# Nine normalisation operations of each chunk: from GpSimd to VectorE, in the same slots

## The chip, the cores and the metric

The kernel runs on one core of a Trainium2 chip. The metric is the device time of one execution in microseconds (us), as a median over several runs. The engines go by the names of the profile: PE is TensorE (PEld its weight load), DVE is VectorE, ACT is ScalarE, POOL is GpSimd, and SP is SyncE, which issues the DMAs.

## The reference

Three stages follow each other: a gated linear attention over complex decay factors, a weighted sum of four MLPs, and one more MLP. Only the first touches what is changed here. Cut to that:

```python
def _attn_ref(q, k, v, a_re, a_im):            # (4, 8, 768, 48) each
    mag = np.sqrt(a_re * a_re + a_im * a_im)
    scale = np.minimum(mag, 0.999) / (mag + 1e-06)
    a_re_n, a_im_n = (a_re * scale, a_im * scale)
    for t in range(S):                          # state S_re, S_im: 48 x 48 per head
        new_re = ar * S_re - ai * S_im
        new_im = ar * S_im + ai * S_re
        S_re, S_im = (new_re + kv, new_im)      # kv: outer product of k and v at t
        y[:, :, t] = np.einsum('bhd,bhde->bhe', q[:, :, t], S_re)
...
x = _moe_ref(x)      # sum over 4 experts of p[:, e] * (relu(x @ w1[e]) @ w2[e])
x = _moe2_ref(x)     # leaky_relu(x @ w_in) @ w_out
```

The normalisation is the second and third line: the magnitude of each decay factor, the scale, and the scaled factors.

## The kernel before

**Chunks and levels.** The sequence of each of the four batches is cut into six chunks of 128 positions, 24 chunks in all; the eight heads lie as four pairs, so a tile of a chunk is 128 partitions by 512 elements. In a chunk the recurrence is computed in seven levels of doubling length. On each level VectorE multiplies `Q` and `K` with cumulative decay factors `T` (steps p and r: two products each, L658, L659 and L680, L681), adds them up (q and a: L690, L699), ScalarE spreads or copies the result (x and k), TensorE forms the scores from `K` and `qx` (s, L908), and VectorE merges them under a mask into the matrix `A` (m, L709 and L713). At the end TensorE makes the output (y, L949), which ScalarE and VectorE split into a high and a low part in `xt` (L513, L771), and the state is carried on (s on VectorE).

**Blocks and slots.** Three chunks give one block of 384 rows for the MLPs. A block takes 48 slots: 32 for the four experts, 16 for the last MLP. In slot j TensorE multiplies the block with a piece of the first weights into `hps` (mlp_in, L994) and a hidden piece of three slots before with the second weights (mlp_out, L1008). Between them ScalarE takes `hps` to `hid` (high part, L538 or L541) and VectorE makes its low part (step `low`, L855 or L860). A multiplication of slot j waits for the low part of slot j - 2 in the expert slots, since it writes the same half of `hps`. The attention of block g + 1 runs beside the MLPs of block g, so each chunk has 16 slots. The first block's attention has no MLP beside it (below: the lead-in), then come seven mixed stages, then the last block's MLPs alone (the tail). In the lead-in and in the first mixed stage the weights are also split into high and low parts (ScalarE L556, GpSimd L399, 48 pieces) and stored.

**What sets the order.** Each engine runs its own list in order; there is no scheduler. The tables `PE_AT`, `ACT_AT`, `DVE_AT` and `POOL_AT` say, for each of the 16 slots of a chunk, which steps the engine does there, and a "+" ahead of a step means that it is done for the next chunk. Semaphores order the engines against each other: `n_act`, `n_pool` and `n_vec` count the steps of the normalisation done on ScalarE, in `norm_products`, and on VectorE.

**The normalisation of the next chunk.** ScalarE squares the two parts (n1 in slot 1), `norm_products` step "a" adds them (L213), ScalarE takes the root and squares it again (n2 in slot 2), VectorE makes the reciprocal in two halves (n1 and n2 in slots 3 and 4: L589, L591, L593), step "b" corrects the root (L216, L219, L221), VectorE clips the magnitude and prepares the reciprocal's correction (n3 and n4 in slot 6: L596, L599, L602), and step "c" forms the scale and the scaled factors `T[0]` (L224, L226, L229, L230, L232). These nine operations of `norm_products` have 128x512 elements in f32 and both inputs in SBUF. They run on GpSimd for chunks 1 to 23; for chunk 0, at the program's start, VectorE runs all nine itself (L864 to L870). The joins t0 to t6 in slots 9 to 12 (L615 to L620) build the `T` of the higher levels from `T[0]`. GpSimd further has `diagonal` ("+d", the product `qk` of L385 for the first scores, which waits until the scores of the chunk before have read `qk`) and `prepare` ("+z", a memset).

Of the kernel before, what the change touches and what calls it, by code (L numbers as in the profile page):

```python
# [39 lines left out]
ACT_AT = {0: ["k1"], 1: ["n1"], 2: ["x3", "n2"], 4: ["k2", "x4"], 5: ["k3", "x5"], 6: ["x6"], 7: ["k4"],  # L40
          8: ["x7", "k5"], 10: ["m6", "k6"], 11: ["m7"], 12: ["t"], 13: ["+k0", "+x1"], 14: ["y", "+v"],
          15: ["s", "+x2"]}
DVE_AT = {0: ["p1", "q1", "m0"], 1: ["r1", "a1", "m1"], 2: ["p2", "r2"], 3: ["q2", "m2", "n1"],
# [3 lines left out]
POOL_AT = {2: ["a"], 4: ["b"], 5: ["+d"], 6: ["c"], 14: ["+z"]}  # L47


EARLY_AT = [j for j in range(SL) if j % SLC not in (0, 1, 9, 10, 11, 12, 13)]  # L50
# [13 lines left out]
def program(nc: bass.Bass, heads_in, values, w1, w2, w_in, w_out, probs, split, out):  # L64
    with ExitStack() as ctx:
# [103 lines left out]
        def n_of(b, c):  # L169
            return b * CB + c  # L170
# [34 lines left out]
        def norm_products(eng, b, c, step):  # L205

            n = n_of(b, c)
            par = c % 2
            ar, ai = (ins[:, par, i].rearrange("p a b -> p (a b)") for i in (2, 3))
            i = n * 9  # L210
            if step == "a":
                eng.wait_ge(n_act, n * 4 + 2)
                eng.tensor_tensor(n_sq[:], n_mag[:], n_err[:], ALU.add).then_inc(n_pool, 1)  # L213
            elif step == "b":
                eng.wait_ge(n_act, n * 4 + 4)
                eng.tensor_tensor(n_err[:], n_sq[:], n_err[:], ALU.subtract).then_inc(n_pool, 1)  # L216
                eng.wait_ge(n_pool, i + 2)
                eng.wait_ge(n_vec, n * 6 + 3)
                eng.tensor_tensor(n_err[:], n_err[:], n_rec[:], ALU.mult).then_inc(n_pool, 1)  # L219
                eng.wait_ge(n_pool, i + 3)  # L220
                eng.tensor_tensor(n_sq[:], n_err[:], n_rec[:], ALU.mult).then_inc(n_pool, 1)  # L221
            else:
                eng.wait_ge(n_vec, n * 6 + 6)
                eng.tensor_tensor(n_sq[:], n_sq[:], n_rec[:], ALU.mult).then_inc(n_pool, 1)  # L224
                eng.wait_ge(n_pool, i + 5)
                eng.tensor_tensor(n_num[:], n_num[:], n_sq[:], ALU.mult).then_inc(n_pool, 1)  # L226
                eng.wait_ge(n_pool, i + 6)
                eng.wait_ge(s_rdy, floor((n - 1) * 2))
                eng.tensor_tensor(T[0][:, par, 0], ar, n_num[:], ALU.mult).then_inc(n_pool, 1)  # L229
                eng.tensor_tensor(T[0][:, par, 2], ai, n_num[:], ALU.mult).then_inc(n_pool, 1)  # L230
                eng.wait_ge(n_pool, i + 8)
                eng.tensor_tensor(T[0][:, par, 1], zero[:].broadcast_to([P, WIDTH]), T[0][:, par, 2],  # L232
                                   ALU.subtract).then_inc(n_pool, 1)
# [118 lines left out]
        @block.gpsimd  # L352
        def _(pool):
            for half_ in range(2):
                pool.memset(ins[96:128, half_].rearrange("p a b c -> p (a b c)"), 0.0).then_inc(gaps[half_], 1)
                pool.wait_ge(gaps[half_], 2)
            pool.memset(ident[:], 0.0).then_inc(consts, 1)
            pool.memset(masks[:], 1.0).then_inc(consts, 1)
            pool.wait_ge(consts, 2)
            pool.affine_select(out=ident[:], in_=ident[:], compare_op=ALU.not_equal, fill=1.0,  # L360
                               base=0, pattern=[[-1, P]], channel_multiplier=1).then_inc(consts, 1)
            for l in range(LV):
                m = 1 << l

                v = masks[:, l].rearrange("p (j m) -> p j m", m=m)
                pool.affine_select(out=v, in_=v, compare_op=ALU.is_ge, fill=0.0, base=0,
                                   pattern=[[-2 * m, 64 // m], [0, m]], channel_multiplier=1).then_inc(consts, 1)
                pool.wait_ge(consts, 4 + 2 * l)
                pool.affine_select(out=v, in_=v, compare_op=ALU.is_ge, fill=0.0, base=m - 1,
                                   pattern=[[2 * m, 64 // m], [0, m]], channel_multiplier=-1).then_inc(consts, 1)  # L370

            def prepare(b, c):
                n = n_of(b, c)
                pool.wait_ge(kt_done, floor(n))
                pool.wait_ge(k_cpd, floor(n * 7))
                pool.sem_inc(passed, 1)
                pool.memset(half(K[:, 0], 1, 1)[:, 1:2], 0.0).then_inc(k_zero, 1)

            def diagonal(b, c):

                n = n_of(b, c)
                pool.wait_ge(in_ld[c % 2], landed(b, c))
                pool.wait_ge(sc_done, floor((n - 1) * 8 + 1))
                q, k = (ins[:, c % 2, i].rearrange("p a b -> p (a b)") for i in (0, 1))
                pool.tensor_tensor(qk[:], q, k, ALU.mult).then_inc(qk_prod, 1)  # L385

            def attend(b, c, what):
                nxt = follower(b, c)
                if nxt and what == "+z":
                    prepare(*nxt)  # L390
                elif nxt and what == "+d":
                    diagonal(*nxt)
                elif nxt:
                    norm_products(pool, *nxt, what)

            def split_low(j):

                pool.wait_ge(w_hi, j + 1)
                pool.tensor_tensor(w_split[:, j % 2, :, 1], w_raw[:, j % RW],  # L399
                                   w_split[:, j % 2, :, 0].bitcast(F32), ALU.subtract).then_inc(w_lo, 1)  # L400

            def phase(att, moe):
                for j in range(SL):
                    if att:
                        for what in POOL_AT.get(j % SLC, []):
                            attend(att[0], att[1] * CT + j // SLC, what)
                    if piece_at(moe, j) is not None:
                        split_low(piece_at(moe, j))

            pool.memset(zero[:], 0.0).then_inc(zero_p, 1)  # L410
            pool.wait_ge(zero_p, 1)
            pool.wait_ge(in_ld[0], landed(0, 0))
            diagonal(0, 0)
            prepare(0, 0)
            phases(phase)
# [151 lines left out]
        def _(dve):  # L567
# [54 lines left out]
            def start_q(n, b, c):  # L622

                dve.wait_ge(in_ld[c % 2], landed(b, c))
                dve.wait_ge(n_pool, n * 9 + 9)
                dve.wait_ge(y_done, floor(n - 1))
                dve.wait_ge(q_rdy, floor(n * 8))
                dve.tensor_tensor(Q[:, c % 2], T[0][:, c % 2, 0::2],
                                  ins[:, c % 2, 0:1].rearrange("p s a b -> p s (a b)").broadcast_to([P, 2, WIDTH]),
                                  ALU.mult).then_inc(q_rdy, 1)  # L630
# [120 lines left out]
            def attend(b, c, what):  # L751
                chunk, what = later(b, c, what)
                if chunk is None:
                    return
                b, c = chunk
                n = n_of(b, c)
                if what == "q":
                    start_q(n, b, c)
                elif what[0] == "p":
                    products_q(n, b, c, int(what[1]))  # L760
                elif what[0] == "q":
                    sum_q(n, b, c, int(what[1]))
                elif what[0] == "r":
                    products_k(n, b, c, int(what[1]))
                elif what[0] == "a":
                    sum_k(n, b, c, int(what[1]))
                elif what == "y":
                    t = c % CT
                    x = xt[:, (c // CT) % 2, :, :, t * C:(t + 1) * C]
                    dve.wait_ge(y_hi, n + 1)  # L770
                    dve.tensor_tensor(x[:, 1], yps[:, 0:DM].rearrange("p (k t) -> p k t", t=C),  # L771
                                      x[:, 0].bitcast(F32), ALU.subtract).then_inc(y_evd, 1)
                elif what[0] == "m":
                    merge(n, int(what[1]))
                elif what[0] == "t":
                    join(b, c, int(what[1]))
                elif what[0] == "n":
                    if follower(b, c):
                        norm(*follower(b, c), int(what[1]))
                else:  # L780
                    state(n, b, c)
# [297 lines left out]
```

## Time and profile before

| | |
|---|---|
| median of 3 runs | 2026.26 us (2023.4 to 2030.06) |
| profiled execution, own time | 2034.75 us |
| its span, first to last instruction | 2032.8 us |
| TensorE busy | 1764.3 us, 87% |
| VectorE busy | 1645.5 us, 81%, 2611 instructions |
| ScalarE busy | 719.0 us, 35% |
| GpSimd busy | 470.5 us, 23%, 327 instructions |
| lead-in | 0 to 243.9 us |
| mixed stages | 243.9 to 1871.2 us, the second to the seventh 223.8 to 231.5 us each |
| tail | 1871.2 to 2032.8 us |

The stages are cut at the first multiplication of each block. An engine is busy while one of its instructions is under way, from its start to its end; a matmul's end is modelled, and the next one starts before it, so that the distance of two starts says more than one duration. On VectorE too an instruction may start some 0.1 us before the end of the one ahead of it. "Idle before" is the time in which the engine did nothing ahead of an instruction, and behind the arrow stands what ended it.

### The profile page before, as it was taken

The page shows a single profiled execution, that of the slowest core. Times are in us where ns is not written, and L with a number is a line of the kernel's source. Part 1 is how long each engine was busy: PE and PEld are TensorE (multiplying, and loading weights), DVE is VectorE, ACT ScalarE, POOL GpSimd, SP SyncE. Part 2 cuts the span into 40 slices and gives each one's busy share as a digit, 9 for nine tenths or more (in the row PEclk, how much of TensorE's full clock was granted, in tenths as well). Part 3 has the DMA queues.
Part 4 walks back from the last instruction along what each step waited for, and adds up shares of the span by engine and source line. Part 5 has one row for each costly group of instructions (what it writes and reads, how often), then busy time and mean ns, then how long its engine had stood idle before and what let it go on. Part 6 is the DMA issues. An engine that isn't in the chain of part 4 may idle for free.

```text
span 2032.8 us, 31308 instructions
## 1 busy us (share of the span) xinstructions
PE 1764.3 (87%) x11112; PEld 1740.0 (86%) x11112; DVE 1645.5 (81%) x2611; ACT 719.0 (35%) x1382; POOL 470.5 (23%) x327
## 2 busy tenths in 40 slices
PE   1445579889899999899899999899899999899999
PEld 1445579889899899899899899898899899899999
DVE  8999998988986987978987987978987987973221
ACT  2334334343332442343342442343332443333112
POOL 3463452432220211211221311212311211200000
PEclk9666799999999999999999999999999999999999
DMA  3565488876664664655664664555664565555866
GB/s 84 161 199 170 140 288 308 263 249 211 192 205 130 202 202 161 185 179 182 189 202 134 203 202 160 172 184 179 185 197 154 187 201 163 166 170 192 265 215 226
DMA packets 154648, 389.03 MB, mean 191 GB/s; under 512 B 17024, under 2 KB 47744, under 8 KB 152192
## 3 DMA queue, kind: packets, MB, share of 16 engines
q1 hardware_dynamic: 154496, 387.04, 60.8%
q8 instruction: 91, 1.49, 0.3%
q14 instruction: 61, 0.50, 0.1%
HBM read 344.51 MB, written 42.47 MB: 190 GB/s over the span
## 4 chain that ended last, share of the span: by engine, by line
PE 49%; DVE 35%; issue 12%; ACT 1%; DVEq 0%; DMA 0%; ACTq 0%; SPq 0%
PE hps L994 18%; PE ops L1008 17%; DVE pk L681 6%; PE sc L908 5%; PE yps L949 5%; DVE pq L659 5%; DVE pq L658 4%; DVE pk L680 3%; DVE A L713 3%; DVE K L699 2%; DVE Q L690 2%; DVE hid L855 2%; DVE n_rec L593 2%; PE sc L962 1%; PE sc L923 1%
## 5 line engine op out<-in xcount | busy, mean ns | idle before, releaser
L1008 PE MATMUL ops<-wb,hid 128*128 128x384 f32 x3456 | 678.5, 341 | 4.8 <-DVE acc L810 2.0
L1008 PEld LDWEIGHTS ops<-wb,hid 128*128 128x128 f32 x3456 | 597.4, 189 | 6.2 <-issue 4.6
L994 PE MATMUL hps<-xt,wa 128*128 128x384 f32 x2304 | 459.0, 344 | 79.3 <-DVE hid L855 79.3
L994 PEld LDWEIGHTS hps<-xt,wa 128*128 128x128 f32 x2304 | 414.0, 193 | 88.8 <-issue 88.8
L908 PE MATMUL sc<-qx,K 128*128 128x128 f32 x2304 | 327.7, 303 | 117.6 <-DVE K L699 103.7
L908 PEld LDWEIGHTS sc<-qx,K 128*128 128x128 f32 x2304 | 320.4, 218 | 126.9 <-issue 126.9
L538 ACT ACTIVATE hid<-hps 128x384 fp32r<-128x384 f32 x256 | 125.7, 491 | 678.4 <-PE hps L994 676.8
L444 ACT ACTIVATE qx<-Q 64x512 f32<-64x512 f32 (+1 forms) x336 | 203.6, 606 | 307.6 <-DVE Q L690 265.7
L994 PE MATMUL hps<-x2t,wa 128*128 128x384 f32 x1152 | 217.5, 335 | 5.6 <-issue 5.4
L855 DVE SCALAR_TENSOR_TENSOR hid<-hps,hid 128x384 fp32r<-128x384 f32 x256 | 139.8, 546 | 84.1 <-ACT hid L538 84.0
L994 PEld LDWEIGHTS hps<-x2t,wa 128*128 128x128 f32 x1152 | 200.7, 188 | 7.2 <-issue 7.2
L681 DVE TENSOR_TENSOR pk<-K,T 128x512 f32<-128x512 f32 x140 | 161.0, 1150 | 0.0
L659 DVE TENSOR_TENSOR pq<-Q,T 128x512 f32<-128x512 f32 x164 | 158.8, 968 | 0.0
L658 DVE TENSOR_TENSOR pq<-Q,T 128x512 f32<-128x512 f32 x164 | 150.2, 916 | 0.5
L699 DVE TENSOR_TENSOR K<-pk 128x512 f32<-128x512 f32 x140 | 145.0, 1036 | 2.6
L690 DVE TENSOR_TENSOR Q<-pq 128x512 f32<-128x512 f32 x164 | 135.9, 829 | 13.0 <-ACT qx L444 9.2
L213 POOL TENSOR_TENSOR n_sq<-n_mag,n_err 128x512 f32<-128x512 f32 x23 | 33.2, 1442 | 477.1 <-ACT n_err L427 477.1
L541 ACT ACTIVATE hid<-hps 128x384 fp32r<-128x384 f32 x128 | 62.5, 489 | 208.5 <-issue 173.6
L399 POOL TENSOR_TENSOR w_split<-w_raw,w_split 128x768 fp32r<-128x768 f32 x48 | 99.4, 2077 | 142.2 <-ACT w_split L556 142.2
L680 DVE TENSOR_TENSOR pk<-K,T 128x512 f32<-128x512 f32 x140 | 122.0, 871 | 0.0
L860 DVE TENSOR_TENSOR hid<-act_t,hid 128x384 fp32r<-128x384 f32 x128 | 78.1, 610 | 53.9 <-ACT act_t L543 53.9
L771 DVE TENSOR_TENSOR xt<-yps,xt 128x384 fp32r<-128x384 f32 x24 | 13.4, 557 | 132.5 <-ACT xt L513 132.5
(95 smaller groups left out, 1893.6 us busy)
## 6 DMA issues: line engine op xcount, KB each, us to landing
wa<-split SPq DMA_DIRECT2D x384, 384.0 KB, 3.3
wb<-split SPq DMA_DIRECT2D x384, 384.0 KB, 4.0
split<-w_split SPq DMA_DIRECT2D x48, 768.0 KB, 4.5
ins<-heads_in SPq DMA_DIRECT2D x48, 384.0 KB, 7.8
w_raw<-w SPq DMA_DIRECT2D x64, 192.0 KB, 4.4
vd<-values SPq DMA_DIRECT2D x24, 192.0 KB, 3.8
out<-acc SPq DMA_DIRECT2D x8, 576.0 KB, 3.4
w_raw<-w_in SPq DMA_DIRECT2D x16, 192.0 KB, 5.7
```

Source lines behind the costliest of these rows:

```text
L444: act.activation(dst[r, 0:planes, :, hf, :].rearrange("p s a (t m) -> p (s a) t m", m=m), src[r].rearrange("p s (a t) m -> p (s a) t m", a ...
L538: act.activation(hid[:, j % RH, 0], hps[:, j % 2, 0:TB], ACT.Relu).then_inc(h_act, 1)
L658: dve.tensor_tensor(tmp[0], q, re(0), ALU.mult).then_inc(q_prod, 1)
L659: dve.tensor_tensor(tmp[1], q[:, ::-1], im(0), ALU.mult).then_inc(q_prod, 1)
L680: dve.tensor_tensor(tmp[2], k, re(1), ALU.mult).then_inc(k_prod, 1)
L681: dve.tensor_tensor(tmp[3], k[:, ::-1], im(1), ALU.mult).then_inc(k_prod, 1)
L690: dve.tensor_tensor(half(Q[:, c % 2], m, 1), tmp[0], tmp[1], ALU.add).then_inc(q_rdy, 1)
L699: dve.tensor_tensor(half(K[:, l % 2], m, 0), tmp[2], tmp[3], ALU.subtract).then_inc(k_rdy, 1)
L855: dve.scalar_tensor_tensor(h[:, 1], hps[:, j % 2, 0:TB], 0.0, h[:, 0].bitcast(F32), ALU.max, ALU.subtract).then_inc(h_lo, 1)
L908: mm = pe.matmul(sc[:, s % 2, cols], ins[:, c % 2, 1, a] if s == 1 else K[:, s % 2, pl, cols], qx[:, s % 2, pl, a].rearrange("p h t -> p ( ...
L994: mm = pe.matmul(hps[:, j % 2, 0:TB], w[:, a, k], x[:, c, k], start=(k + a + c == 0), stop=(k == KT_ - 1 and a == 1))
L1008: mm = pe.matmul(ops[:, t, 0:DM], hid[:, j % RH, a, t * C:(t + 1) * C], wb[:, j % RB, c], start=first and a + c == 0, stop=last and a == 1)
```

## The change

Steps "a", "b" and "c" leave the table of GpSimd and enter that of VectorE in the slots 2, 5 and 7. In slot 2 "a" stands between p2 and r2, in slot 5 "b" stands between a3 and p4, in slot 7 "c" stands between a4 and p5. (On GpSimd's own list "b" stood in slot 4 and "c" in slot 6; there they started when what they wait for was ready.) `norm_products` itself, its waits and its semaphores are the same; it is called with the other engine. Chunks 1 to 23 are changed, 9 x 23 = 207 operations.

```diff
--- before.py
+++ after.py
@@ -40,11 +40,11 @@
 ACT_AT = {0: ["k1"], 1: ["n1"], 2: ["x3", "n2"], 4: ["k2", "x4"], 5: ["k3", "x5"], 6: ["x6"], 7: ["k4"],
           8: ["x7", "k5"], 10: ["m6", "k6"], 11: ["m7"], 12: ["t"], 13: ["+k0", "+x1"], 14: ["y", "+v"],
           15: ["s", "+x2"]}
-DVE_AT = {0: ["p1", "q1", "m0"], 1: ["r1", "a1", "m1"], 2: ["p2", "r2"], 3: ["q2", "m2", "n1"],
-          4: ["a2", "p3", "q3", "n2"], 5: ["m3", "r3", "a3", "p4", "q4"], 6: ["n3", "m4", "n4", "r4"],
-          7: ["a4", "p5", "q5", "m5"], 8: ["r5", "a5", "p6", "q6"], 9: ["r6", "+t0"], 10: ["a6", "+t1"],
+DVE_AT = {0: ["p1", "q1", "m0"], 1: ["r1", "a1", "m1"], 2: ["p2", "+a", "r2"], 3: ["q2", "m2", "n1"],
+          4: ["a2", "p3", "q3", "n2"], 5: ["m3", "r3", "a3", "+b", "p4", "q4"], 6: ["n3", "m4", "n4", "r4"],
+          7: ["a4", "+c", "p5", "q5", "m5"], 8: ["r5", "a5", "p6", "q6"], 9: ["r6", "+t0"], 10: ["a6", "+t1"],
           11: ["+t2", "+t3"], 12: ["+t4", "+t5", "+t6", "+q"], 13: ["+p0", "+r0"], 14: ["y", "+q0"], 15: ["s"]}
-POOL_AT = {2: ["a"], 4: ["b"], 5: ["+d"], 6: ["c"], 14: ["+z"]}
+POOL_AT = {5: ["+d"], 14: ["+z"]}
 
 
 EARLY_AT = [j for j in range(SL) if j % SLC not in (0, 1, 9, 10, 11, 12, 13)]
@@ -390,8 +390,6 @@
                     prepare(*nxt)
                 elif nxt and what == "+d":
                     diagonal(*nxt)
-                elif nxt:
-                    norm_products(pool, *nxt, what)
 
             def split_low(j):
 
@@ -756,6 +754,8 @@
                 n = n_of(b, c)
                 if what == "q":
                     start_q(n, b, c)
+                elif what in ("a", "b", "c"):
+                    norm_products(dve, b, c, what)
                 elif what[0] == "p":
                     products_q(n, b, c, int(what[1]))
                 elif what[0] == "q":
```

VectorE in slots 5 and 6 of the program's second chunk (the other chunks have the same rows). Before, with the semaphores that each operation waits for; `pk`, `pq` are products, `K`, `Q` the sums, `n_...` the normalisation:

```order
L680 TENSOR_TENSOR pk<-K,T 128x512 [waits k_cpd,k_rdy]
L681 TENSOR_TENSOR pk<-K,T 128x512
L699 TENSOR_TENSOR K<-pk 128x64x8 [waits sc_done,k_prod]
L658 TENSOR_TENSOR pq<-Q,T 128x512 [waits q_rdy,t_step]
L659 TENSOR_TENSOR pq<-Q,T 128x512
L690 TENSOR_TENSOR Q<-pq 128x32x16 [waits qx_rdy,q_prod]
L596 SCALAR_TENSOR_TENSOR n_num<-n_err,n_mag 128x512 [waits n_pool]
L599 TENSOR_SCALAR n_num<-n_num 128x512 [waits n_vec]
L713 COPY_PREDICATED A<-masks,sc 128x64x8 [waits sc_done,masked]
L602 TENSOR_SCALAR n_sq<-n_sq 128x512 [waits n_pool]
L680 TENSOR_TENSOR pk<-K,T 128x512 [waits k_cpd,k_rdy]
L681 TENSOR_TENSOR pk<-K,T 128x512
```

Now (the lines of VectorE's own steps have moved up by two: L697 is L699 of before):

```order
L697 TENSOR_TENSOR K<-pk 128x64x8 [waits sc_done,k_prod]
L216 TENSOR_TENSOR n_err<-n_sq,n_err 128x512 [waits n_act]
L219 TENSOR_TENSOR n_err<-n_err,n_rec 128x512 [waits n_vec,n_pool]
L221 TENSOR_TENSOR n_sq<-n_err,n_rec 128x512 [waits n_pool]
L656 TENSOR_TENSOR pq<-Q,T 128x512 [waits q_rdy,t_step]
L657 TENSOR_TENSOR pq<-Q,T 128x512
L688 TENSOR_TENSOR Q<-pq 128x32x16 [waits qx_rdy,q_prod]
L594 SCALAR_TENSOR_TENSOR n_num<-n_err,n_mag 128x512 [waits n_pool]
L597 TENSOR_SCALAR n_num<-n_num 128x512 [waits n_vec]
L711 COPY_PREDICATED A<-masks,sc 128x64x8 [waits sc_done,masked]
L600 TENSOR_SCALAR n_sq<-n_sq 128x512 [waits n_pool]
L678 TENSOR_TENSOR pk<-K,T 128x512 [waits k_cpd,k_rdy]
```

The three operations of "b" stand between the sum a3 and the products of level 4; those of "c" follow the sum a4 in the same way.

GpSimd in a mixed stage. Before, one chunk from its memset to the next:

```order
L377 MEMSET K 128x256
L213 TENSOR_TENSOR n_sq<-n_mag,n_err 128x512
L216 TENSOR_TENSOR n_err<-n_sq,n_err 128x512
L219 TENSOR_TENSOR n_err<-n_err,n_rec 128x512
L221 TENSOR_TENSOR n_sq<-n_err,n_rec 128x512
L385 TENSOR_TENSOR qk<-ins 128x512
L224 TENSOR_TENSOR n_sq<-n_sq,n_rec 128x512
L226 TENSOR_TENSOR n_num<-n_num,n_sq 128x512
L229 TENSOR_TENSOR T<-ins,n_num 128x512
L230 TENSOR_TENSOR T<-ins,n_num 128x512
L232 TENSOR_TENSOR T<-zero,T 128x512
L377 MEMSET K 128x256
```

Now, the same part:

```order
L385 TENSOR_TENSOR qk<-ins 128x512
L377 MEMSET K 128x256
L385 TENSOR_TENSOR qk<-ins 128x512
L377 MEMSET K 128x256
L385 TENSOR_TENSOR qk<-ins 128x512
```

Only the product `qk` and the memset are left, one of each for a chunk.

## Rows read from the trace of the kernel before

**Rows 1.** Busy time by stage: PE, PEld, DVE, ACT, POOL; PEclk, DMA, GB/s.

```profile
0.00:243.90 243.90, 102.57 (x516) 97.60 (x517) 230.65 (x308) 83.38 (x136) 110.32 (x84) 0.73 0.52 152
...
956.40:1186.10 229.70, 214.46 (x1390) 212.17 (x1389) 195.84 (x324) 84.82 (x168) 46.52 (x33) 0.98 0.59 181
```

**Rows 2.** Waits of the mixed stage 956.4 to 1186.1: total us, times, longest.

```profile
DVE xt L771 <- ACT xt L513: 16.7, 3, 7.5
...
PE hps L994 <- DVE hid L855: 10.2, 4, 3.6
...
PE sc L908 <- DVE K L699: 4.4, 3, 1.8
```

**Rows 3.** Timeline of TensorE, that stage's second chunk: start, us, instruction, [idle before].

```profile
1062.46 1.82 PE L994 MATMUL hps<-xt,wa 128*128 128x384 f32 x9 [1.52 <-DVE hid L855]
...
1074.33 0.94 PE L994 MATMUL hps<-xt,wa 128*128 128x384 f32 x4 [3.57 <-DVE hid L855]
```

**Rows 4.** Timeline of VectorE, second chunk, and one row of the third.

```profile
1034.41 1.33 DVE L709 COPY_PREDICATED A<-ident,sc 128x1024 f32<-128x1024 int32 x1 [0.32 <-PE sc L889]
...
1038.01 1.32 DVE L713 COPY_PREDICATED A<-masks,sc 128x512 f32<-128x512 int32 x1
...
1040.23 1.78 DVE L659 TENSOR_TENSOR pq<-Q,T 128x512 f32<-128x512 f32 x1
...
1066.51 0.54 DVE L855 SCALAR_TENSOR_TENSOR hid<-hps,hid 128x384 fp32r<-128x384 f32 x1
...
1068.21 1.77 DVE L658 TENSOR_TENSOR pq<-Q,T 128x512 f32<-128x512 f32 x1
1069.91 1.77 DVE L659 TENSOR_TENSOR pq<-Q,T 128x512 f32<-128x512 f32 x1
1071.71 1.41 DVE L690 TENSOR_TENSOR Q<-pq 128x512 f32<-128x512 f32 x1
...
1073.64 0.54 DVE L855 SCALAR_TENSOR_TENSOR hid<-hps,hid 128x384 fp32r<-128x384 f32 x1
...
1122.60 1.33 DVE L713 COPY_PREDICATED A<-masks,sc 128x512 f32<-128x512 int32 x1
```

**Rows 5.** Timeline of GpSimd in the same two stretches.

```profile
1040.11 1.35 POOL L213 TENSOR_TENSOR n_sq<-n_mag,n_err 128x512 f32<-128x512 f32 x1 [22.62 <-ACT n_err L427]
...
1057.65 1.72 POOL L385 TENSOR_TENSOR qk<-ins 128x512 f32<-128x512 f32 x1
...
1066.12 1.62 POOL L226 TENSOR_TENSOR n_num<-n_num,n_sq 128x512 f32<-128x512 f32 x1
1067.82 1.62 POOL L229 TENSOR_TENSOR T<-ins,n_num 128x512 f32<-128x512 f32 x1
...
1071.20 1.37 POOL L232 TENSOR_TENSOR T<-zero,T 128x512 f32<-128x512 f32 x1
...
1122.69 1.29 POOL L213 TENSOR_TENSOR n_sq<-n_mag,n_err 128x512 f32<-128x512 f32 x1 [30.59 <-ACT n_err L427]
```

**Rows 6.** Timeline of VectorE at the program's start, chunk 0.

```profile
22.98 0.69 DVE L229 TENSOR_TENSOR T<-ins,n_num 128x512 f32<-128x512 f32 x1
23.59 0.68 DVE L230 TENSOR_TENSOR T<-ins,n_num 128x512 f32<-128x512 f32 x1
24.31 0.69 DVE L232 TENSOR_TENSOR T<-zero,T 128x512 f32<-128x512 f32 x1
25.03 0.69 DVE L615 TENSOR_TENSOR pt<-T 128x512 f32<-128x512 f32 x1
```

**Rows 7.** Busy time behind four stops of TensorE; PEclk is the granted clock.

```profile
998.90:1006.90 8.00, 7.97 (x38) 8.00 (x39) 7.86 (x15) 1.31 (x3) 0.00 (x0) 0.67 0.31 100
1074.30:1082.30 8.00, 7.97 (x42) 8.00 (x43) 7.86 (x14) 1.32 (x3) 0.00 (x0) 0.79 0.30 98
295.40:301.40 6.00, 5.14 (x34) 4.82 (x34) 5.93 (x7) 1.97 (x4) 2.23 (x2) 1.00 0.81 256
310.60:316.60 6.00, 5.96 (x28) 5.95 (x29) 5.33 (x24) 0.60 (x2) 0.00 (x0) 0.72 0.95 316
```

## Prediction

> **What bounds the kernel now.** I read the table by stage first. The lead-in (attention for three chunks alone) takes 243.9 us and VectorE is busy 230.65 of them: VectorE bounds it. A mixed stage (three attention chunks beside one block of the two MLPs) takes 229.7 us; TensorE is busy 214.46, VectorE 195.84 [rows 1]. There are seven mixed stages, the first somewhat longer, and a tail of the MLP alone. So a mixed stage looks bound by TensorE, and the question is what the missing 15 us are. The waits of one stage answer it: 10.2 us for the low half of `hid` and 4.4 us for the product `K`, both made by VectorE. Elsewhere VectorE waits for TensorE, 16.7 us of it before `xt` [rows 2]. Within a chunk the bound changes sides. In slots 0 to 8 VectorE runs without idle time and TensorE catches up with it; from slot 8 to 15 TensorE runs through and VectorE waits. The timeline of TensorE shows the catching up: in the second chunk of the stage it stops 1.52 us at slot 7 and 3.57 us at slot 9 [rows 3]. The first chunk has the same two stops; the third, which waits on `K`, has three that sum to 4.4 us [rows 2]. Whatever shortens VectorE between slot 0 and slot 8 takes that much from these stops, about 5.1, 5.1 and 4.4 us a stage, and not more.
>
> **What GpSimd costs VectorE now.** The stops lie just behind the stretches in which GpSimd works. VectorE's product L659 takes 1.78 us beside GpSimd's L213, and L658, L659 and L690 take 1.77, 1.77 and 1.41 us beside L229 to L232 [rows 4, 5]. Undisturbed, the same form (two SBUF inputs, 128x512) takes 0.68 to 0.69 us [rows 6]. L855 beside L226 takes 0.54 us, the same as at 1073.64 with GpSimd idle: it reads PSUM and one SBUF tile [rows 4]. L713 (mask from SBUF, data from PSUM) takes 1.33 us beside the third chunk's L213, as it does at that level with GpSimd idle. So GpSimd delays the VectorE operations that have two inputs in SBUF, by about 1.1 us each when they meet near its start, and no others.
>
> **The change, part by part.** (1) Removed: the delays from nine GpSimd operations a chunk. By starts of successive VectorE operations against their undisturbed spacing (0.61 us, 0.73 where one needs the other's result [rows 6]) the second chunk's are 1.10, 0.81, 0.37, 1.09, 1.08, 0.63, 1.10, 1.08 and 0.72 us (the first and the last three are in [rows 4]), sum 8.0; the first chunk gives 8.2, the third 7.9. I take 8.0.
> (2) Added on VectorE: the same nine. Chunk 0 runs them there already: L229 to L230 is 0.61 us, L230 to L232 and L232 to the next 0.72 to 0.73 [rows 6]. Five of the nine have to wait for the one before, four stand free: 5 x 0.73 + 4 x 0.61 = 6.1 us, all in slots 2 to 7, where nothing hides it.
> The Trainium skill (VectorE: DVE Perf Modes, "The DRAIN you can't avoid") says that a semaphore between chained operations costs nothing extra; by that it would be 9 x 0.61 = 5.5 us. The rows here show 0.12 us for it, and I keep 6.1.
> (3) Moved: the product `qk` (L385) stays on GpSimd, but nothing stands ahead of it any more. Now it runs at 1057.65, in slot 5, behind L221 [rows 5], and costs the VectorE operation beside it 0.96 us. After the change it waits only for the current chunk's first scores, which end just before VectorE's L709 at 1034.41 [rows 4]. It then runs beside L709 (1.33 us) and L855 (0.54 us), which read PSUM, and these outlast it if it takes the 1.3 us of L213 [rows 5]: 0 instead of 0.96 us. It might land elsewhere: between 0 and 0.96 saved; I take 0.96 since the operations beside it are of the undelayed kind.
> (4) Waits: step "a" now stands in VectorE's queue behind p2 and waits for ScalarE's squares, with r2, q2 and all later work behind it. ScalarE had them ready at 1040.11, when L213 started [rows 5]; VectorE reaches the slot 0.6 us after 1040.23 [rows 4], so 0.7 us remain. Nothing else in the chain is nearer: ScalarE's root waits for "a" as before, and VectorE asks for the root 4 us later. If this cover were gone it would cost what ScalarE is late, and r2 and `hid` would be late with it. Step "c" ends in slot 7; its reader, the first join, stands in slot 9.
> Net on VectorE by slot 8: 8.0 - 6.1 + 0.96 = 2.9 us a chunk. The first of TensorE's two stops in a chunk goes (by slot 6 the delays saved exceed the operations added by 1.7 us against 1.52), and the second shrinks from 3.57 to 2.2 us, so 2.9 of 5.1 us come back; of the third chunk's 4.4 us likewise 2.9. What is late next is still VectorE in slot 8, then TensorE.
> (5) Sum: six mixed stages of the regular kind have 17 chunks with these steps (the last chunk has no follower): 17 x 2.9 = 49 us. In the lead-in and the first mixed stage GpSimd also splits weights between these steps, so `qk` may not get free: 1.9 to 2.9 us for 6 chunks, taken 2.4: 14 us.
> (6) TensorE's clock. After the stops of 3.6 us the granted clock is at the lower of its two levels for a part of the next 8 us: the mean is 0.67 in the first chunk and 0.79 in the second [rows 7], which is 8 x 0.33 = 2.6 and 8 x 0.21 = 1.7 us of TensorE time, and TensorE is the bound there. Eleven of the twelve such stops in these stages show it, about 2 us each: 22 us. Shorter stops of 2.0 us occur three times in the first mixed stage; one was followed by it (0.72), two not (1.00; the one at 394 us is like the one at 295) [rows 7]. With stops of 2.2 us I expect a third to stay: 14.5 us come back; the bounds are 0 and 22.
> Together 49 + 14 + 14.5 = 78 us. The profiled execution took 2034.75 us, of which 2032.8 are its span, so 1957 by its own time; the runs' median is 8.5 us lower, so **1948 us**.
>
> **Rivals.** (A) The smaller gain: the delays go, but the lower clock stays behind the 2.2 us stops, and `qk` still meets a delayed operation. Then 17 x 1.9 + 6 x 1.9 = 44 us: 1982, or 1960 to 1982 when only one of the two fails. For it: one stop of 2.0 us did bring the lower clock. Against: `qk` has no other wait.
> (B) The other side, slower: VectorE just gets more work. If the long operations were long of themselves (their strides differ from level to level) and not because of GpSimd, nothing is given back and 6.1 us a chunk come on top in a stretch with no idle time: 23 x 6.1 = 140 us, 2166. It turns slower as soon as less than 6.1 of the 8.0 us come back. For it: VectorE is the busier engine in the lead-in, 95%. Against: the same line and form is 0.68 in one slot and 1.77 in another, and the long ones are those beside GpSimd [rows 4, 5].
> The Trainium skill (Perfetto Trace Analysis, "Optimizing Scalar/DVE Operations") says that with VectorE saturated it may make sense to hand work to GpSimd, though between these two it might not help: its first half is this rival, and rows 4 speak for its second.
> (C) No change: TensorE's time is full anyway, and its stops only move, for example to slot 13, where VectorE waits for `xt`. Then 2026. Against: from slot 9 on TensorE runs on without a stop until the next chunk, so what it gains there it keeps.
>
> **How the numbers follow.** Forecast (gain of 60 to 100 us): 0.62. Rival A (20 to 60): 0.25. More than 100: 0.04. Rival C: 0.03. Rival B or a late "a": 0.06. About 0.3% is what a measurement of this kernel can tell from no change; so faster 0.91, same 0.03, slower 0.06. The range: at the low end 17 x 3.1 + 6 x 2.9 + 22 + 5 for the clock in the first mixed stage = 97 us: 1929, less 3 us of scatter between runs: 1926. At the high end rival A with both failures, 1982. That leaves out B, C and the extremes, under 2 in 10.
>
> **What would show it.** Right: L658, L659, L681 and L699 at 0.68 to 0.69 us in every slot of the mixed stages; L213 to L232 on VectorE at 0.6 to 0.7 us; `qk` beside L709; TensorE's stops in a chunk one of about 2.2 us; a mixed stage of about 218 us (229.7 - 8.7 - 2 to 4 for the clock); a lead-in of about 236 us. Wrong: long VectorE operations with GpSimd idle (B); VectorE waiting for ScalarE ahead of L213; stops unchanged in sum with VectorE's waits for `xt` longer (C); stops of 2 us followed by the lower clock throughout (A).

## The result: 3.0% faster, and the profile after

The kernel after takes 1967.12 us (median; 1963.01 to 1968.39), beside 2028.16 us for the kernel before on the same chip: a ratio of 0.9698, 95% interval 0.9672 to 0.9723. Its profiled execution took 1967.03 us (span 1965.3), against 2034.75 us before.

The page's line of busy times:

```profile
PE 1745.7 (89%) x11112; PEld 1724.2 (88%) x11112; DVE 1569.5 (80%) x2818; ACT 716.3 (36%) x1382; POOL 143.5 (7%) x120
```

VectorE runs 207 instructions more and is busy 76 us less than before (1645.5 us). GpSimd falls from 470.5 to 143.5 us. The busy time by stage, columns as in [rows 1], for the lead-in and the mixed stage that answers to the one shown there:

```profile
0.00:227.10 227.10, 99.08 (x517) 94.13 (x517) 213.17 (x335) 81.60 (x136) 66.06 (x57) 0.72 0.54 163
...
920.00:1139.50 219.50, 209.92 (x1390) 208.14 (x1389) 186.56 (x351) 84.75 (x169) 4.87 (x6) 1.00 0.61 189
```

The lead-in is 16.8 us shorter (243.9 to 227.1), the first mixed stage 6.5 us (255.4 to 248.9), the six regular mixed stages together 44.0 us (1371.9 to 1327.9), the tail 0.2 us. The waits of this stage, beside [rows 2]:

```profile
DVE xt L771 <- ACT xt L511: 16.2, 3, 7.0
PE hps L994 <- DVE hid L855: 7.0, 4, 2.4
...
DVE A L711 <- PE sc L908: 2.6, 2, 1.4
...
PE sc L908 <- DVE K L697: 1.9, 1, 1.9
```

TensorE's waits for VectorE have shrunk from 10.2 and 4.4 us to 7.0 and 1.9 us. The wait before `xt` is where it was. One row is new in this stage: VectorE waits twice in the stage for TensorE's scores, ahead of the merge under the mask (L711, which was L713). The timelines of the stage's second chunk show where. VectorE:

```profile
993.99 1.35 DVE L707 COPY_PREDICATED A<-ident,sc 128x1024 f32<-128x1024 int32 x1 [0.33 <-PE sc L889]
...
1000.42 0.69 DVE L213 TENSOR_TENSOR n_sq<-n_mag,n_err 128x512 f32<-128x512 f32 x1
...
1006.18 1.32 DVE L711 COPY_PREDICATED A<-masks,sc 128x512 f32<-128x512 int32 x1 [1.22 <-PE sc L908]
...
1017.00 0.68 DVE L216 TENSOR_TENSOR n_err<-n_sq,n_err 128x512 f32<-128x512 f32 x1
1017.72 0.69 DVE L219 TENSOR_TENSOR n_err<-n_err,n_rec 128x512 f32<-128x512 f32 x1
1018.44 0.69 DVE L221 TENSOR_TENSOR n_sq<-n_err,n_rec 128x512 f32<-128x512 f32 x1
1019.05 0.68 DVE L656 TENSOR_TENSOR pq<-Q,T 128x512 f32<-128x512 f32 x1
```

GpSimd's only operation there besides the memset, then TensorE:

```profile
994.00 1.29 POOL L385 TENSOR_TENSOR qk<-ins 128x512 f32<-128x512 f32 x1 [16.93 <-PE sc L889]
```

```profile
1002.50 1.72 PE L994 MATMUL hps<-xt,wa 128*128 128x384 f32 x9
1004.06 1.95 PE L908 MATMUL sc<-qx,K 128*128 128x128 f32 x16
...
1021.68 1.80 PE L994 MATMUL hps<-xt,wa 128*128 128x384 f32 x9 [1.16 <-DVE hid L855]
...
1032.32 1.83 PE L994 MATMUL hps<-xt,wa 128*128 128x384 f32 x9 [2.37 <-DVE hid L855]
```

The operations take 0.68 to 0.69 us on VectorE, and `qk` runs beside L707. "a" starts without a wait. TensorE's two stops [rows 3] are both still there: 1.52 us became 1.16, 3.57 us became 2.37. The merge of level 2 at 1006.18 waits 1.22 us for scores that TensorE had made without any idle time ahead of them.

### The profile page after: what moved, and what is told of

It reads as the page before. It is cut to its first block, busy times and chain, and to the rows that moved or that the text cites. A ratio compares the mean times of both kernels' runs of the same rounds, so it can differ in the third digit from the quotient of the medians.

```text
span 1965.3 us, 31308 instructions
## 1 busy us (share of the span) xinstructions
PE 1745.7 (89%) x11112; PEld 1724.2 (88%) x11112; DVE 1569.5 (80%) x2818; ACT 716.3 (36%) x1382; POOL 143.5 (7%) x120
## 4 chain that ended last, share of the span: by engine, by line
PE 57%; DVE 30%; issue 9%; ACT 2%; DVEq 0%; DMA 0%; ACTq 0%; SPq 0%
PE hps L994 22%; PE ops L1008 20%; PE sc L908 7%; PE yps L949 5%; DVE pq L656 3%; DVE pq L657 3%; DVE A L711 3%; DVE pk L679 3%; DVE pk L678 2%; DVE n_rec L591 2%; DVE K L697 2%; DVE hid L855 2%; PE sc L962 1%; DVE Q L688 1%; PE sc L889 1%
## 5 line engine op out<-in xcount | busy, mean ns | idle before, releaser
L908 PE MATMUL sc<-qx,K 128*128 128x128 f32 x2304 | 316.8, 297 | 91.3 <-DVE K L697 78.4
L908 PEld LDWEIGHTS sc<-qx,K 128*128 128x128 f32 x2304 | 310.4, 212 | 97.5 <-issue 97.5
L711 DVE COPY_PREDICATED A<-masks,sc 128x512 f32<-128x512 int32 x120 | 113.9, 949 | 17.7 <-PE sc L908 17.6
L688 DVE TENSOR_TENSOR Q<-pq 128x512 f32<-128x512 f32 x164 | 114.7, 699 | 12.9 <-ACT qx L442 9.0
L656 DVE TENSOR_TENSOR pq<-Q,T 128x512 f32<-128x512 f32 x164 | 120.7, 736 | 0.5
L657 DVE TENSOR_TENSOR pq<-Q,T 128x512 f32<-128x512 f32 x164 | 117.1, 714 | 0.0
L397 POOL TENSOR_TENSOR w_split<-w_raw,w_split 128x768 fp32r<-128x768 f32 x48 | 93.5, 1954 | 312.8 <-ACT w_split L554 312.8
L860 DVE TENSOR_TENSOR hid<-act_t,hid 128x384 fp32r<-128x384 f32 x128 | 70.1, 548 | 53.6 <-ACT act_t L541 53.6
L697 DVE TENSOR_TENSOR K<-pk 128x512 f32<-128x512 f32 x140 | 108.2, 772 | 2.6
L679 DVE TENSOR_TENSOR pk<-K,T 128x512 f32<-128x512 f32 x140 | 107.0, 764 | 0.0
L678 DVE TENSOR_TENSOR pk<-K,T 128x512 f32<-128x512 f32 x140 | 104.0, 743 | 0.0
```

The lines of the kernel that those rows point to most:

```text
L656: dve.tensor_tensor(tmp[0], q, re(0), ALU.mult).then_inc(q_prod, 1)
L657: dve.tensor_tensor(tmp[1], q[:, ::-1], im(0), ALU.mult).then_inc(q_prod, 1)
L678: dve.tensor_tensor(tmp[2], k, re(1), ALU.mult).then_inc(k_prod, 1)
L679: dve.tensor_tensor(tmp[3], k[:, ::-1], im(1), ALU.mult).then_inc(k_prod, 1)
L688: dve.tensor_tensor(half(Q[:, c % 2], m, 1), tmp[0], tmp[1], ALU.add).then_inc(q_rdy, 1)
L697: dve.tensor_tensor(half(K[:, l % 2], m, 0), tmp[2], tmp[3], ALU.subtract).then_inc(k_rdy, 1)
```

## The experiments

Every ratio is to the kernel before, measured on the same chip with the experiment. "Six stages" is the sum of the regular mixed stages, 1371.9 us before and 1327.9 after.

**Is it GpSimd's reading that costs VectorE time?** The kernel after, with nine idle GpSimd instructions a chunk in the old slots with the old waits, in the mixed stages but the first; the normalisation itself stays on VectorE. Once they are products of two tiles, once memsets of about the same length.

```diff
-POOL_AT = {5: ["+d"], 14: ["+z"]}
+POOL_AT = {0: ["+d"], 2: ["a"], 4: ["b"], 6: ["c"], 14: ["+z"]}
...
+                elif nxt:
+                    shadow(*nxt, what)
...
+                for _ in range({"a": 1, "b": 3, "c": 5}[what]):
+                    pool.wait_ge(shadowed, made[0])
+                    pool.tensor_tensor(flat[:, 2 * WIDTH:3 * WIDTH], flat[:, 0:WIDTH], flat[:, WIDTH:2 * WIDTH], ALU.mult).then_inc(shadowed, 1)
+                    made[0] += 1
```

In the second kernel the product is `pool.memset(flat[:, 0:1408], 0.0)`.

> The changed kernel, and beside it GpSimd runs nine idle products a chunk (128x512, both inputs in SBUF, into memory that nobody reads by then) behind the same waits as before; nobody waits for them. Only in the mixed stages 2 to 7 (17 chunks). Theory (a GpSimd operation delays the VectorE operations that have both inputs in SBUF): about 8 us of delays a chunk come back, of which VectorE's new wait of 1.2 us at the mask of level 2 takes up a part, so 6.8 us for 12 chunks and 7.5 for 5: 119 us, and 10 to 20 us of TensorE's lower clock: 2085 to 2110 us. L656, L657, L679 and L697 are at 1.3 to 1.8 us again where a product runs. Rival (VectorE's long operations are long by their own strides, and the gain came from shorter chains between the engines): 1967 us, within 5.

> The same as shadow_tt, but the nine idle operations are memsets of 1408 elements, 1.4 us each or about as long as the products: they write SBUF and read nothing. Theory (what delays is the reading from SBUF by GpSimd): 1967 us, within 6, and VectorE's operations stay at 0.68 to 0.69 us. Rival (any busy GpSimd delays VectorE): as shadow_tt, 2085 to 2110 us.

Measured: 2105.32 us with products (two runs; ratio 1.0371, 1.035 to 1.0391), 1963.13 us with memsets (0.9671, 0.9655 to 0.9687, the same as after within the intervals). Timelines of GpSimd and of VectorE beside the five instructions of "c", with products:

```profile
999.80 8.40 POOL L417 TENSOR_TENSOR w_raw<-w_raw 128x512 f32<-128x512 f32 x5 [7.09 <-DVE n_sq L626]
```

```profile
1003.60 1.77 DVE L225 TENSOR_TENSOR n_sq<-n_sq,n_rec 128x512 f32<-128x512 f32 x1
1005.41 1.66 DVE L227 TENSOR_TENSOR n_num<-n_num,n_sq 128x512 f32<-128x512 f32 x1
1007.11 1.65 DVE L230 TENSOR_TENSOR T<-ins,n_num 128x512 f32<-128x512 f32 x1
1008.68 0.68 DVE L231 TENSOR_TENSOR T<-ins,n_num 128x512 f32<-128x512 f32 x1
```

and with memsets:

```profile
1019.73 6.61 POOL L417 MEMSET w_raw<- 128x1408 f32 x5 [5.40 <-DVE n_sq L626]
```

```profile
1021.86 0.69 DVE L225 TENSOR_TENSOR n_sq<-n_sq,n_rec 128x512 f32<-128x512 f32 x1
1022.58 0.69 DVE L227 TENSOR_TENSOR n_num<-n_num,n_sq 128x512 f32<-128x512 f32 x1
1023.31 0.69 DVE L230 TENSOR_TENSOR T<-ins,n_num 128x512 f32<-128x512 f32 x1
```

The products make VectorE's operations more than twice as long until GpSimd is done at 1008.20 (0.69 us becomes 1.65 to 1.77), and not after; a GpSimd that is as busy but only writes costs nothing. So the cause is a GpSimd instruction that reads SBUF (in every run here it reads two tiles) beside a VectorE operation with two SBUF inputs, not the load on GpSimd, its waits or the strides of VectorE's operands (rival B). The Trainium skill (SBUF — State Buffer, "SBUF: two separate sides") says the same, that two SBUF inputs on VectorE collide only with a GpSimd operation that reads SBUF, and the two kernels above agree, 2105.32 us against 1963.13.

**`qk` alone.** The kernel before, with only "+d" in slot 0, which brings `qk` beside L709 with the nine operations still on GpSimd.

```diff
-POOL_AT = {2: ["a"], 4: ["b"], 5: ["+d"], 6: ["c"], 14: ["+z"]}
+POOL_AT = {0: ["+d"], 2: ["a"], 4: ["b"], 6: ["c"], 14: ["+z"]}
```

> The kernel before, with GpSimd's product qk moved from slot 5 to slot 0 of its list, ahead of step a; all else as before. Theory (there it runs beside VectorE's masks, which read PSUM, and delays nothing): 0.96 us for 17 chunks and 0 to 6 us in the first two stages: 16 to 22 us less, about 2008 us. VectorE's sum K in slot 5 is at 0.69 instead of 1.64 us. Rival (the delay only moves to another operation, or lies under a wait): 2027 us, within 5.

Measured: 2016.77 us, ratio 0.9935 (0.992 to 0.995), 12.6 us less. TensorE's stops in a second chunk, from its timeline:

```profile
1051.45 1.80 PE L994 MATMUL hps<-xt,wa 128*128 128x384 f32 x9 [0.58 <-DVE hid L855]
1063.32 1.82 PE L994 MATMUL hps<-xt,wa 128*128 128x384 f32 x9 [3.59 <-DVE hid L855]
```

The first stop shrinks by 0.94 us, which is the price of `qk` in the prediction (0.96); the second is unchanged, since both stops follow the same engine and the gain was already spent at the first. In the profiled executions the stops of the six stages sum to 70.8 us beside 87.0, and the six stages take 13.9 us less; the lower clock came no less often (58.0 us of it beside 54.6), since the 3.6 us stops remained. The two spans differ by 18.4 us, which is within the 16 to 22 expected. The medians differ by 12.6 us only, because the profiled execution of before was one of its slower ones (2034.75 us, beside medians of 2028 to 2031).

**Each step handed back.** The kernel after, with one of "a", "b", "c" back in GpSimd's old slot, in three kernels; shown is "c". For "b" and "c" `qk` stays in slot 0; for "a" it stays as in after and so queues behind "a".

```diff
-          7: ["a4", "+c", "p5", "q5", "m5"], 8: ["r5", "a5", "p6", "q6"], 9: ["r6", "+t0"], 10: ["a6", "+t1"],
+          7: ["a4", "p5", "q5", "m5"], 8: ["r5", "a5", "p6", "q6"], 9: ["r6", "+t0"], 10: ["a6", "+t1"],
...
-POOL_AT = {5: ["+d"], 14: ["+z"]}
+POOL_AT = {0: ["+d"], 6: ["c"], 14: ["+z"]}
...
+                elif nxt:
+                    norm_products(pool, *nxt, what)
```

> The changed kernel, with step a (L213, one operation a chunk) back on GpSimd in slot 2; steps b and c stay on VectorE. Theory (in slots 2 and 3 a delay is covered by VectorE's wait of 1.2 us for the scores of level 2, so step a gained nothing there): the mixed stages stay within 3 us in sum, the first two stages lose up to 4: 1964 to 1972 us, and the wait at the mask of level 2 shrinks from 1.2 us to 0 to 0.3. Rival (step a counts in full, with qk behind it): 1.1 + 0.96 - 0.61 = 1.45 us for 17 chunks, 1990 us or more.

> The kernel after, with step "b" (three operations) back on GpSimd in its slot of before (4), and "+d" in slot 0. Theory (delays in slots up to 3 are covered by VectorE's wait for TensorE, those from slot 4 on are not): b's operations delayed VectorE in before by .81 (slot 3, covered), .37 and 1.09 us (slot 5), so 1.45 us count, against 2.06 for the three operations on VectorE: 0.6 us a chunk are gained, 17 x 0.6 = 10 us, less 5 to 9 us in the lead-in and the first mixed stage, where the splits queue behind b: 1958 to 1972 us, with the six regular mixed stages together about 1318 us against 1327.9. Rival (an operation on GpSimd always costs VectorE more than on VectorE itself): 2.27 against 2.06 or more, 1972 us or slower, with stages of 1331 us or more.

> The kernel after, with step "c" (five operations) back on GpSimd in its slot of before (6), and "+d" in slot 0 so that qk stays where it ran in after. Theory (two-SBUF-input operations on GpSimd delay VectorE; VectorE bounds from slot 4 on): in the trace of before the five operations of c delayed VectorE by 1.08 + .63 + 1.10 + 1.08 + .73 = 4.6 us, on VectorE they take 3.4, so each chunk loses 1.2 us from a stretch that bounds: 17 x 1.2 = 20 us, and some us more in the lead-in and the first mixed stage, where the splits queue behind c: 1985 to 2000 us; stops of TensorE in the first two chunks 3.5 -> about 4.7 us in sum, in the third 1.9 -> 3.1. Rival (the number of VectorE's operations in that stretch decides): 3.4 us less on VectorE and no stop left that they fed, 1915 to 1957 us, faster than after.

Measured: "a" back 1979.99 us (ratio 0.9752, 0.9737 to 0.9766), "b" back 1960.62 us (0.9658, 0.9643 to 0.9673), "c" back 2004.08 us (0.9867, 0.984 to 0.9895). By stage, against after, in us (the row of `qk` is the kernel before against the one with `qk` alone moved; stages are cut as ahead, at the first multiplication of each block):

| on GpSimd instead | lead-in | first mixed | six stages |
|---|---|---|---|
| "a", 1 operation (and `qk` behind it) | +9.3 | -2.2 | +5.7 |
| "b", 3 operations | +5.2 | -0.9 | -11.2 |
| "c", 5 operations | +2.3 | +0.1 | +32.7 |
| `qk` in slot 5 | +1.5 | +4.4 | +13.9 |
| sum | +18.3 | +1.4 | +41.1 |
| the whole change, before - after | +16.8 | +6.5 | +44.0 |

The parts come near the whole in the lead-in and in the six stages, though they are not quite independent (`qk` moves with "a"); in the first mixed stage they do not, and that stays open. Each row compares two single executions. In the six stages those of after, of after with n1 moved (below) and of after with memsets agree within 0.2 us, but before took 1371.9 us and before with n1 moved, which has the same median, 1363.4: the rows that go by before (`qk` and the whole) are uncertain by some 8 us. "a" back was expected at 1964 to 1972 us, with up to 4 us lost in the first two stages and up to 3 in the others; it lost 7.1 and 5.7. The gain of the regular stages is step "c" and `qk`; "b" on VectorE costs time there. Why "a" hardly counts is seen where "a" is back. VectorE, then GpSimd:

```profile
1009.21 1.78 DVE L659 TENSOR_TENSOR pq<-Q,T 128x512 f32<-128x512 f32 x1
1010.92 1.78 DVE L680 TENSOR_TENSOR pk<-K,T 128x512 f32<-128x512 f32 x1
...
1015.87 1.31 DVE L713 COPY_PREDICATED A<-masks,sc 128x512 f32<-128x512 int32 x1
```

```profile
1009.08 1.36 POOL L213 TENSOR_TENSOR n_sq<-n_mag,n_err 128x512 f32<-128x512 f32 x1 [22.61 <-ACT n_err L427]
1010.41 1.74 POOL L385 TENSOR_TENSOR qk<-ins 128x512 f32<-128x512 f32 x1
```

Two operations lose 1.1 us each, less 0.6 for the one that VectorE no longer does: 1.6 us. But the merge at 1015.87 no longer waits 1.22 us, so most of it was covered; 0.4 us in 17 chunks would be 6.5 us, and 5.7 were measured. Where "b" is back, VectorE shows what counts, and the wait that covers the rest:

```profile
1006.32 1.32 DVE L713 COPY_PREDICATED A<-masks,sc 128x512 f32<-128x512 int32 x1 [1.22 <-PE sc L910]
...
1015.22 1.04 DVE L680 TENSOR_TENSOR pk<-K,T 128x512 f32<-128x512 f32 x1
1016.18 1.77 DVE L681 TENSOR_TENSOR pk<-K,T 128x512 f32<-128x512 f32 x1
```

0.36 + 1.09 = 1.45 us of delays stand against 2.05 us for the three operations on VectorE (1017.00 to 1019.05 in after). TensorE's stops in that chunk and in the same chunk with "c" back:

```profile
1021.23 1.80 PE L996 MATMUL hps<-xt,wa 128*128 128x384 f32 x9 [0.57 <-DVE hid L857]
1032.04 3.11 PE L996 MATMUL hps<-xt,wa 128*128 128x384 f32 x9 [2.53 <-DVE hid L857]
```

```profile
1036.91 1.80 PE L996 MATMUL hps<-xt,wa 128*128 128x384 f32 x9 [1.16 <-DVE hid L857]
1048.78 1.80 PE L996 MATMUL hps<-xt,wa 128*128 128x384 f32 x9 [3.60 <-DVE hid L857]
```

"b" changes the first stop by 0.6 us, "c" the second by 1.2, as expected. "c" cost 32.7 us in the six stages, not the 20 expected (and the kernel ended above the 1985 to 2000 us given), since with stops of 3.6 us the lower clock is back as well: behind 10 of 12 such stops, for 51.2 us beside 27.3 in after.

**Is VectorE's wait at the level-2 merge lost time?** n1, the first half of the reciprocal, ahead of m2 in slot 3, in after and, as a control, in before.

```diff
-DVE_AT = {0: ["p1", "q1", "m0"], 1: ["r1", "a1", "m1"], 2: ["p2", "+a", "r2"], 3: ["q2", "m2", "n1"],
+DVE_AT = {0: ["p1", "q1", "m0"], 1: ["r1", "a1", "m1"], 2: ["p2", "+a", "r2"], 3: ["q2", "n1", "m2"],
```

> The changed kernel, with VectorE's reciprocal step n1 ahead of the mask m2 in slot 3, so that it fills the wait for the scores of level 2. Theory (the changed kernel loses 1.2 us there in the first and second chunk of a mixed stage, and that is what the forecast missed): 12 x 1.2 = 15 us less, up to 7 more by TensorE's clock: 1945 to 1953 us; TensorE's stops in such a chunk sum to 2.3 instead of 3.5 us. Rival (the wait is not on the path, or n1 then waits for ScalarE's root): 1967 us, within 5.

> The kernel before with the same exchange (n1 ahead of m2). Theory: there the delays by GpSimd in slots 2 and 3 stand in place of that wait, VectorE does not wait at m2, so nothing is won: 2027 us, within 6. Rival (n1 early is a gain of its own): 2012 us or less.

Measured: 1965.17 us in after (ratio 0.9688, 0.9673 to 0.9704), 2030.3 us in before (1.0002, 0.9988 to 1.0016). Before has no such wait, and nothing changes. In after the expected gain did not come: the wait only moves on by one slot, from 1.22 us at the merge to 1.08 us, and the first stop falls from 1.16 to 0.88 us only. VectorE, then ScalarE:

```profile
1009.88 0.69 DVE L688 TENSOR_TENSOR Q<-pq 128x512 f32<-128x512 f32 x1 [1.08 <-ACT qx L442]
```

```profile
1007.60 0.49 ACT L536 ACTIVATE hid<-hps 128x384 fp32r<-128x384 f32 x1 [4.42 <-PE hps L994]
1007.98 0.62 ACT L464 ACTIVATE K<-K 128x512 f32<-128x512 f32 x1
1008.50 1.27 ACT L442 ACTIVATE qx<-Q 64x512 f32<-64x512 f32 x2
```

VectorE waits for ScalarE's `qx`, which stands behind ScalarE's copy of `hps`, which waits 4.42 us for TensorE. Up to slot 4 TensorE's pace sets the time; only from there on is VectorE the engine that is behind.

**Step "c" behind the second stop.** The five operations in slot 9, just ahead of their reader; then the same with n1 ahead of m2; then that with "b" on GpSimd and "+d" in slot 0.

```diff
-          7: ["a4", "+c", "p5", "q5", "m5"], 8: ["r5", "a5", "p6", "q6"], 9: ["r6", "+t0"], 10: ["a6", "+t1"],
+          7: ["a4", "p5", "q5", "m5"], 8: ["r5", "a5", "p6", "q6"], 9: ["r6", "+c", "+t0"], 10: ["a6", "+t1"],
```

> The changed kernel, with step c (five operations, 3.4 us) in slot 9, just ahead of its reader t0, instead of slot 7. Theory (VectorE bounds slots 3 to 8 and TensorE the rest, and VectorE has idle time ahead of xt): the stops of 3.5 us in the first and second chunk and of 1.9 us in the third go: 12 x 3.4 + 5 x 1.9 = 50 us, and 5 to 13 us by the clock: 1905 to 1920 us. Rival (slots 9 to 12 become late instead, TensorE stops there): 1950 to 1967 us.

> Both: step c in slot 9 and n1 ahead of m2. Theory: with c out of the way 0.1 us of stops are left, so n1 brings little more: within 5 us of c_late, 1900 to 1920 us. Rival (slot 9 to 12 late): as c_late's rival, less 10 us.

> The kernel after, with b on GpSimd (slot 4), c on VectorE in slot 9 ahead of t0, n1 ahead of m2 in slot 3, and "+d" in slot 0: the arrangement c_late_n1 (1939 us) with b handed back. Theory: the 0.6 us a chunk of b come from slots 4 and 5, ahead of the stop in slot 7 (1.16 us), which shrinks by that: 17 x 0.6 = 10 us, less 5 to 9 us in the lead-in and the first mixed stage: 1934 to 1942 us, that is no clear gain over c_late_n1. Rival as for b_back: slower than 1945.

Measured: 1942.1 us (ratio 0.9577, 0.9559 to 0.9594), 1939.0 us (0.9558, 0.9544 to 0.9573) and 1934.35 us (0.9528, 0.9513 to 0.9543). All beat both kernels, the last by 4.7% over before. TensorE's stops in a second chunk with "c" late:

```profile
1009.78 1.80 PE L994 MATMUL hps<-xt,wa 128*128 128x384 f32 x9 [1.16 <-DVE hid L855]
1028.94 1.80 PE L994 MATMUL hps<-xt,wa 128*128 128x384 f32 x9 [1.05 <-DVE hid L855]
1031.99 1.80 PE L1008 MATMUL ops<-wb,hid 128*128 128x384 f32 x9 [1.25 <-DVE acc L810]
```

The stop at slot 9 is gone, but VectorE is now late in slots 10 and 11, for `hid` and for the sum `acc`: that is the part of the expected gain (to 1905 to 1920 us, with n1 moved 1900 to 1920) that did not come, as the rival had it, though the time lies below the rival's 1950 to 1967. In the last kernel the first stop is 0.35 us in the same chunk, the others 1.20 and 1.24; its time is as expected.

## Why the prediction came out right, and 19 us too low

The forecast was 1948 us, 1926 to 1982; measured 1967. In the profiled executions, 78 us were forecast and 67.7 came; the remaining 8.5 us are the distance from the profiled execution of before to its median, which the prediction carried over to after, where it is nearly zero (1967.03 beside 1967.12).

| term | forecast, us | found, us |
|---|---|---|
| TensorE's stops in 17 chunks | 17 x 2.9 = 49 | 12 x 1.56 + 5 x 2.5 = 31 |
| TensorE's clock | 14.5 | 10.7 |
| lead-in and first mixed stage | 14 | 16.8 + 6.5 = 23.3 |
| sum | 78 | 65, of the 67.7 |

**The step that failed** is "in slots 0 to 8 VectorE runs without idle time and TensorE catches up with it". VectorE ran without idle time, but in the first four slots TensorE's scores were ready only just before VectorE came for them, so that the delays of slots 2 and 3, once gone, became a wait at the level-2 merge. The rows of before show it, TensorE's scores of level 2 and VectorE's merge:

```profile
1044.48 1.95 PE L908 MATMUL sc<-qx,K 128*128 128x128 f32 x16
```

```profile
1046.60 1.32 DVE L713 COPY_PREDICATED A<-masks,sc 128x512 f32<-128x512 int32 x1
```

The merge starts 2.12 us behind the start of the scores, and VectorE had been idle for only 0.1 us; in after it waits 1.22 us and starts 2.12 us behind them as well (1004.06 and 1006.18). So it is in 11 of the 12 first and second chunks of before's regular mixed stages and in all 12 of after: VectorE already came just in time. In slots 2 and 3 1.10 + 0.81 us were removed and 0.6 us added for "a": 1.3 us, and the new wait is 1.22 us. Of the forecast 2.9 us a chunk 1.6 are left, and 1.56 is what the stops lost. The prediction's split by stop agrees: it had 1.7 us gained by slot 6, which less 1.3 is 0.4 (the first stop fell by 0.36), and 1.2 us after that (the second fell by 1.20). In the third chunk, where no wait at the merge appears, 2.5 of the forecast 2.9 us came. The kernels with "a" back and with n1 ahead of m2 show the same from the other side. A row without idle time says that an engine had nothing to wait for, not how far behind it was.

**Right: (1) and (2).** The delays were GpSimd's (the two kernels with idle GpSimd work), and the nine operations cost what was forecast: the row starts give 0.72, 0.72 and 0.61 us for "b" where the prediction had two at 0.73 and one at 0.61. By the rule of the Trainium skill named there (VectorE: DVE Perf Modes, "The DRAIN you can't avoid") each would be 0.61; the rows show 0.72 for those that need the result ahead of them.

**Right: (3) and (4).** `qk` ran beside L707 with no delay, worth 0.94 us at a stop when moved alone. "a" did not wait for ScalarE.

**Right in direction, its size not settled: (6), the clock.** The lower level was granted for 54.6 us of the six stages in before and for 27.3 in after. In before 6.1 us of that fell within stops, where TensorE stood, in after 0.4; the rest, at half speed, is 24.2 and 13.5 us of TensorE time, so 10.7 us came back. A third of the shorter stops was to keep it; 6 of 12 did, and 2 of the five stops of 1.9 to 2.1 us in the third chunks. Busy time behind two stops of 2.36 and 2.37 us in after, columns as in [rows 7]:

```profile
812.30:820.30 8.00, 8.00 (x43) 8.00 (x44) 7.86 (x14) 1.29 (x3) 0.00 (x0) 0.79 0.33 100
1032.30:1040.30 8.00, 7.98 (x56) 8.00 (x57) 7.86 (x14) 2.42 (x6) 0.00 (x0) 1.00 0.37 105
```

But the 10.7 us rest on two executions. Before with n1 moved has nearly the same stops (84.9 us in sum beside 87.0) and was granted the lower level for 34.1 us, 17.0 us of TensorE time; after with n1 moved has 34.1 us too, 16.6. So the same stops cost 24 us in one execution and 17 in another, which is most of the 8 us between these two in the six stages.

**Mis-sized: the lead-in and the first mixed stage,** 14 forecast against 23.3. VectorE bounds the lead-in, so each delay there counts in full. The delays beside the 27 normalisation operations of the lead-in sum to 26.7 us (each VectorE operation's length over that of its undisturbed form, put to the GpSimd operation that ran first), and their work on VectorE is 3 x 6.1 = 18.3 us: 8.4 us are gained. The other 8 us were not in the sum: the delays beside the weight splits, which stay on GpSimd, fell from 35.6 to 27.4 us. `qk` did not get free there (4.1 us in both). GpSimd's splits over the whole program, before and after:

```profile
L399 POOL TENSOR_TENSOR w_split<-w_raw,w_split 128x768 fp32r<-128x768 f32 x48 | 99.4, 2077 | 142.2 <-ACT w_split L556 142.2
```

```profile
L397 POOL TENSOR_TENSOR w_split<-w_raw,w_split 128x768 fp32r<-128x768 f32 x48 | 93.5, 1954 | 312.8 <-ACT w_split L554 312.8
```

Before, GpSimd waited 142 us for its splits, after 313 us: less often does one stand behind other work and start late. With "a" back the splits' delays are 35.2 us again, with "b" 31.3, with "c" 26.4. A step's own delays (3.2, 8.9, 14.7 us) less its work on VectorE (1.8, 6.2, 10.2), with the splits' change, and with 1.1 us less beside `qk` where it stands in slot 0 ("b" and "c"), give +9.2, +5.5 and +2.4 us, beside +9.3, +5.2 and +2.3 measured for the lead-in. That the splits collide more because they start late is read from these sums; it was not tested by itself.

**The rivals.** B's cause, long operations of themselves, is refuted by the products; its sum was the one to fear: where the delays are not given back (the kernel with products keeps them and the nine operations) the kernel is 3.7% slower than before. For step "b" alone it holds: 1.45 us given back for 2.05. The gain lies on the border between the forecast's 60 to 100 us and A's 20 to 60: it is 61 us by the two medians measured together and 59 by the median that the prediction started from. A's cause was not what happened, though: `qk` got free in the mixed stages and part of the clock came back. C did not happen: the stops shrank in sum, and VectorE's waits before `xt` did not grow (16.2 us in the stage beside 16.7).

## What to carry to other kernels

Price an operation on GpSimd by the VectorE operations that it meets, slot by slot: here one that reads SBUF cost VectorE 0.4 to 1.1 us, and 0.6 to 0.7 us when VectorE did it itself, so that in these slots "c" is cheaper on VectorE and "b" on GpSimd. Before a delay on the path is counted as gain, ask when the data that the delayed engine needs next is ready: if that is just before it comes for it, the delay gone becomes a wait, and a row without idle time doesn't show it; handing one delay back does. And look whether work in the stretch where its engine is late can be moved out of it: "c" in slot 9 gave 25 us more than "c" in slot 7, on the same engine.

## What the runs showed of the hardware that was not expected

The collision lengthens both sides. GpSimd's `qk` takes 1.29 us beside L707 and 1.74 us when it meets VectorE's two-input products, while these go from 0.69 to 1.78. Five memsets that took 6.61 us in a row left VectorE's 0.69 us as they were.

TensorE's clock went with the length of the stops in the six stages: of the stops of 3.6 us 11 of 12 were followed by the lower level in before and 10 of 12 with "c" back, of those of 2.4 us 6 of 12 in after, and of the 43 stops of 0.6 to 1.25 us in the kernel with "c" late none. The 25 us of that kernel are therefore more than its stops lost, 12.4 us in the six stages (55.7 to 43.3): in the second chunk, where a stop of 2.4 us became one of 1.05 and one of 1.25, their sum hardly fell, but the lower level was no longer granted behind them; in after it had cost 13.5 us of TensorE's time.
